# Routing the first expert layer in two passes, the first of them inside attention

## The diff under test

The router of the first expert layer gets the two passes of the second. The block `first_route` is gone. The first 16 of the 24 columns of logits (SOON) are routed inside the attention block: VectorE chooses experts after step N-3, ranks after step N-2, makes the one-hot tables in step N-1, and lists the first table's slots after its last copy of x. These slots are whole ones only, in the order of experts 0 to 7. All 24 columns are completed by VectorE beside slots 0 to 5 of the layer, and the second table holds what is left, experts 7 to 0; so the layer makes 16 loads of weights instead of 8, counting the two made ahead. SP issues the weights of experts 0 and 1 in steps N-2 and N-1, between stores of x. To make room for them, the weights share their SBUF with attention's input ring, and the first route's tiles share that of attention's scratch tiles, through the class `Carve`, which hands out pieces of a flat tile. Slots 0 to 7 of the first layer are now unrolled, so that work can be placed between them.

```diff
-        re = t_.sb("re", [P, RING, H, 2, D])
-        im = t_.sb("im", [P, RING, H, 2, D])
-        q_sb = t_.sb("q", [P, RING, H, 2, D])
-        k_sb = t_.sb("k", [P, RING, H, 2, D])
-        wa = t_.sb("wa", [P, 2, H, 2, D])
-        wb = t_.sb("wb", [P, 2, H, 2, D])
-        ls = t_.sb("ls", [P, 2, H, 2, D])
+        re, im, q_sb, k_sb = (ring[:, :, i].rearrange("p r (h j d) -> p r h j d", h=H, j=2) for i in range(4))
+        pairs_of = arena[:, 0:8 * H * 2 * D].rearrange("p (i z h j d) -> p i z h j d", i=4, z=2, h=H, j=2)
+        wa, wb, ls, tot_l = (pairs_of[:, i] for i in range(4))
+        tot_t = arena[:, 8 * H * 2 * D:].rearrange("p (r h d) -> p r h d", r=RING, h=H)
...
+        counts_in, cells_in = (t_turn["hat", N - 1, 2 * HP - 2 + i] for i in range(2))
+        spare = [ps_t[counts_in % 2][:, 256 * i:256 * i + route.spans[0] * E] for i in range(2)]
+        cells = ps_t[cells_in % 2][:, 0:3 * 32]
...
+                    if m == N - 2:
+                        sp.wait_ge(cleared, 1)
+                        rows = modality.bitcast(I32).rearrange("(i p j z) -> j p i z", p=HALF, j=2, z=2)
+                        for j in range(2):
+                            sp.dma_start(ids[j * HALF:(j + 1) * HALF], rows[j]).then_inc(ids_loaded, 16)
+                    if m >= N - 2:
+                        sp.wait_ge(hats, 4 * (2 * (m - N + 2) + 10))
+                        first_expert(sp, m - N + 2)
...
+                    if m == N - 3:
+                        route.exponent(act, 1, 0, route.spans[0])
...
+                def clear_arena():
+                    dve.wait_ge(grown, N)
+                    dve.wait_ge(shrunk, N)
+                    dve.wait_ge(tan_made, N)
+                    dve.wait_ge(s_full, s_turn["phase", N - 1] + 1)
+                    dve.wait_ge(t_full, t_turn["step", N - 1] + 1)
+                    dve.wait_ge(e_made, 2 * N)
+                    dve.wait_ge(hats, 4 * N)
+                    dve.wait_ge(rest, REST + 1)
+                    nc.vector.memset(code[:], 0.0).then_inc(cleared, 1)
+                    dve.wait_ge(cleared, 1)
+
+                def make_code():
+                    nc.vector.tensor_scalar(const["token"][HALF:P], const["token"][HALF:P], 1.0 - P, None,
+                                            ALU.add).then_inc(moved, 1)
+                    dve.wait_ge(moved, 6)
+                    dve.wait_ge(ids_loaded, 32)
+                    nc.vector.scalar_tensor_tensor(out=code[:], in0=ids[:, :, 0], scalar=Route.BIG,
+                                                   in1=const["token"][:], op0=ALU.mult, op1=ALU.add)\
+                        .then_inc(coded, 1)
+                    dve.wait_ge(coded, 1)
...
+                    if m == N - 1:
+                        route.hots(dve, 1)
...
                     each((exponents,), a[1:])
+                    if m == N - 3:
+                        clear_arena()
+                        route.prepare(dve, nc.vector)
+                        route.choose(dve, 0, route.spans[0], None, False)
+                    if m == N - 2:
+                        route.gates(dve, 1, 0, route.spans[0])
+                        route.spread(dve, 1, True, 0, *spare)
+                        make_code()
+                route.order(dve, table, 0)
                 copy_x(N - 1, 1)
-                dve.wait_ge(rest, REST)
-                nc.vector.tensor_scalar(const["token"][HALF:P], const["token"][HALF:P], 1.0 - P, None,
-                                        ALU.add).then_inc(moved, 1)
...
+                    if m == N - 2:
+                        pe.wait_ge(t_free, counts_in + 1)
+                        route.count_chosen(pe, 1, *spare)
...
                 turn_back(N - 1, 1)
+                pe.wait_ge(t_free, cells_in + 1)
+                route.fill(pe, 1, cells)
...
+        if self.forced:
+            self.then(dve, nc.vector.memset(used, 1.0))
+            if g:
+                self.then(dve, nc.vector.tensor_copy(self.ends[:, 1, 0:E], self.end[0:1, 0]))
...
-def first_route(nc, const, modality, table, prefetch):
...
+SOON = 16
 WHOLE = 8
...
-    STATIC = ((0, 20), (WHOLE, 24))
+    STATIC = ((WHOLE, 20), (WHOLE, 24))
...
+        def within(T):
+            return ps_r[:, 0:T * E]
+
+        def over_all(T):
+            return ps_r[:, 256:256 + T * E]
...
+            return tables[L][0 if isinstance(n, int) and n < WHOLE else 1]
...
+                def load_next(L, k, e, held_by):
+                    sp.wait_ge(w_loaded[k % BUFFERS], 32 * (k // BUFFERS + LOADS[L]))
+                    before = sp.value_load(held_by, min_val=0, max_val=NSLOT)
+                    sp.wait_ge(slot_done, count(before - 1 + BASE[L], credit=2))
+                    sp.sem_inc(granted, 1)
+                    load_expert(sp, weights, k % BUFFERS, e, w1s[L], w2s[L])
...
+                for k in range(2, E):
+                    load_next(0, k, k, tables[0][0]["ends"][0:1, k - 2:k - 1])
+                sp.wait_ge(ready[0], 2)
                 t0 = tables[0][1]
                 ends = [sp.value_load(t0[which][0:1, j:j + 1], min_val=16, max_val=16 * NSLOT)
                         for j in range(DEEP) for which in ("gathers", "scatters")]
-                for k in range(BUFFERS, E):
-                    load(0, t0, k, t0["ends"][0:1, k - 2:k - 1], 0)
-                sp.wait_ge(ready, 1)
+                for k in range(E, 2 * E):
+                    load_next(0, k, 2 * E - 1 - k, t0["ends"][0:1, k - 2:k - 1])
...
+                    if (L, n) == (0, WHOLE - AHEAD):
+                        pool.wait_ge(ready[0], 2)
...
+                    if (L, n) == (0, 0):
+                        first.choose(dve, first.spans[0], first.T, None, True)
+                    if (L, n) == (0, 2):
+                        first.gates(dve, 2, first.spans[0], first.T)
+                        first.spread(dve, 2, False, 1, within(first.T), over_all(first.T))
+                        first.hots(dve, 2)
+                        first.order(dve, tables[0][1], 1)
+                    if (L, n) == (0, 5):
+                        first.lists(dve, 2, tables[0][1], 1, cells, ready[0])
+                        biases(1, slice(WHOLE, NSLOT))
...
+                    if (L, n) == (0, 2):
+                        first.count_chosen(pe, 2, within(first.T), over_all(first.T))
+                    if (L, n) == (0, 5):
+                        first.fill(pe, 2, cells)
...
+        ring = t_.sb("ring", [P, RING, 4, 2 * DX])
+        arena = t_.sb("arena", [P, 8 * 2 * DX + RING * DX])
...
+            "w1": by_buffer[:, :, 0].rearrange("p b (c f) -> p b c f", f=F),
+            "w2": by_buffer[:, :, 1].rearrange("p b (c n) -> p b c n", n=DX),
...
+        hot_tiles = ([carve.sb("row_hot", [P, SOON, P]), None], [carve.sb("slot_hot", [P, SOON, 3, 32]), None])
+        first = Route(nc, carve, Tools(nc, ctx, "r0_"), const, const["logit"], code, NSLOT, (SOON, N // P), hot_tiles,
+                      True)
```

More of the change, by code:

```diff
@@ L864, in __init__ @@
         self.gate = t_.sb("gate", [P, T])
-        self.in_tile = t_.sb("in_tile", [P, E, T])
-        self.going = t_.sb("going", [P, E, T])
-        self.upto = t_.sb("upto", [P, E, T])
+        self.in_tile_all = t_.sb("in_tile", [P, E * T])
+        self.going = [t_.sb(f"going{g}", [P, E, spans[g]]) for g in range(2)]
+        self.upto_all = t_.sb("upto", [P, E * T])
         self.tiles_i = t_.sb("tiles_i", [P, E], I32)
@@ L909, in chunks, with prepare, fit @@
         return range(0, cols, self.CHUNK)
[L911 to L923, removed]
+    def prepare(self, eng, engine):
+        for g in range(2):
+            engine.memset(self.going[g][:], 1.0).then_inc(self.made, 1)
+        engine.memset(self.place[:], self.BIG).then_inc(self.made, 1)
+        eng.wait_ge(self.made, 3)
+        for g in range(2):
+            engine.memset(self.going[g][:, :, 0:1], 0.0).then_inc(self.made, 1)
+    def fit(self, flat, T):
+        return flat[:, 0:self.E * T].rearrange("p (e t) -> p e t", t=T)
     def exponent(self, act, turn, a, b):
@@ L928, in exponent, with count_chosen, fill @@
         self.nc.scalar.activation(self.numer[:, a:b], self.numer[:, a:b], ACT.Exp).then_inc(self.exped, 1)
-    def count_chosen(self, pe, turn):
-        W = self.T * self.E
+    def count_chosen(self, pe, turn, within, over):
+        T = self.spans[turn - 1]
         pe.wait_ge(self.chosen_ready, turn)
[L934 to L939, removed]
+        flat = self.chosen[:, 0:T].rearrange("p t e -> p (t e)")
+        self.nc.tensor.matmul(within, self.const["before"][:], flat, start=True, stop=True)
+        self.nc.tensor.matmul(over, self.const["ones"][:], flat, start=True, stop=True).then_inc(self.ranked, 1)
+    def fill(self, pe, turn, cells):
+        cols = self.spans[turn - 1]
+        hots_before = len(self.chunks(self.spans[0])) if turn > 1 else 0
+        row_hot, slot_hot = self.row_hots[turn - 1], self.slot_hots[turn - 1]
         pe.wait_ge(self.scaled, 2 * turn)
```

(105 more changed lines are left out.)

290 lines of the change are left out of this document (122 added, 168 removed).

## What the kernel has to compute

```python
def attention(q, k, v, a_re, a_im):              # B, H, S, D = 4, 8, 768, 48
    mag = sqrt(a_re**2 + a_im**2)
    scale = minimum(mag, 0.999) / (mag + 1e-6)
    a = (a_re + 1j * a_im) * scale
    S = 0
    for t in range(768):
        S = a[:, :, t, :, None] * S + outer(k[:, :, t], v[:, :, t])
        y[:, :, t] = einsum('bhd,bhde->bhe', q[:, :, t], real(S))
    return y
x = attention(...).transpose(0, 2, 1, 3).reshape(3072, 384)

def moe(x, w_gate, w1, w2, bias=0):              # 8 experts, w1 384x1024, w2 1024x384
    logits = x @ w_gate + bias                   # the second layer: modality_bias[modality_id]
    e = argmax(logits, axis=1)
    gate = softmax(logits)[arange(3072), e]
    return gate[:, None] * (relu(x @ w1[e]) @ w2[e])   # each token through its own expert
out = moe(moe(x, ...), ..., bias=modality_bias[modality_id])
```

## The kernel as it stood

| | |
|---|---|
| time, median of 3 | 976.63 us (975.61 to 978.94) |
| the profiled execution | 971.24 us, span 969.6 us |
| TensorE busy | 860.1 us (89%) |
| VectorE / ScalarE / GpSimd busy | 434.9 / 296.6 / 303.6 us |
| the two expert matmuls, 54 slots in both layers | 302.3 and 287.6 us |
| TensorE busy in 300 to 310, 310 to 320, 320 to 330, 330 to 340 us | 4.66, 0.50, 5.97, 2.20 us |
| VectorE busy in 280 to 290, 290 to 300 us | 3.20, 4.62 us |
| DMA | 102.41 MB, mean 106 GB/s |

### One profiled run, no edit

The page is one execution under the profiler, slowest core; times in us unless marked ns, Lnnn a source line. Parts: engine busy times, 40 slices in busy tenths (PEclk is TensorE's granted clock), DMA queues, the critical chain, the costliest instruction groups (busy, mean ns, idle before and its releaser), DMA issues.

```text
span 969.6 us, 17506 instructions
## 1 busy us (share of the span) xinstructions
PE 860.1 (89%) x6096; PEld 711.5 (73%) x6097; DVE 434.9 (45%) x1075; ACT 296.6 (31%) x472; POOL 303.6 (31%) x338
## 2 busy tenths in 40 slices
PE   1469999989995389999999999996999999999995
PEld 0248788888895377788778887784888887788773
DVE  7679486785934733344334544864180000000000
ACT  6957696877441011111111111111110111111110
POOL 6564736446100123223222322142102222222221
PEclk9869999998998679999999999998999999999998
DMA  9243554723222773241404414045001141014320
GB/s 285 41 128 98 126 124 115 188 51 82 46 63 49 281 258 129 83 156 41 163 32 154 169 40 161 17 143 210 18 18 51 34 172 41 32 32 170 104 97 22
DMA packets 124704, 102.41 MB, mean 106 GB/s; under 512 B 94892, under 2 KB 114388, under 8 KB 124496
## 3 DMA queue, kind: packets, MB, share of 16 engines
q1 hardware_dynamic: 117392, 80.27, 27.5%
q0 software_dynamic: 7232, 21.05, 6.6%
HBM read 82.42 MB, written 20.05 MB: 106 GB/s over the span
## 4 chain that ended last, share of the span: by engine, by line
PE 62%; issue 1%; DMA 1%; POOL 0%; DVE 0%; ACT 0%; POOLq 0%
PE e_ps_h L1619 30%; PE e_ps_y L1628 29%; PE e_ps_x L1607 2%; PE e_ps_t L945 1%; DMA e_x<-x_dram,e_of 1%; POOL out_dram L1433 0%; DVE e_y L1519 0%; ACT e_x_t L1468 0%; PE e_ps_r L935 0%; PE e_ps_r L936 0%; POOL e_of L1414 0%; POOLq L1344 0%; POOLq L1431 0%; POOLq L1411 0%; POOLq L1417 0%
## 5 line engine op out<-in xcount | busy, mean ns | idle before, releaser
L1619 PE MATMUL e_ps_h<-e_x_t,all_w 128*128 128x128 f32 x2592 | 302.3, 277 | 4.1 <-issue 4.1
L1619 PEld LDWEIGHTS e_ps_h<-e_x_t,all_w 128*128 128x128 f32 x2592 | 297.6, 194 | 4.9 <-issue 4.9
L1628 PE MATMUL e_ps_y<-all_w,e_h 128*128 128x384 f32 x864 | 287.6, 486 | 0.0
L1628 PEld LDWEIGHTS e_ps_y<-all_w,e_h 128*128 128x128 f32 x864 | 160.0, 190 | 100.2
L1519 DVE TENSOR_SCALAR e_y<-e_ps_y,all_t_gate 128x384 f32<-128x384 f32 x54 | 33.4, 618 | 397.3 <-PE e_ps_y L1628 394.3
L1479 ACT ACTIVATE e_h<-e_ps_h 128x512 f32<-128x512 f32 x108 | 64.5, 598 | 241.0 <-PE e_ps_h L1619 241.0
L1468 ACT COPY e_x_t<-e_ps_x 128x384 f32<-128x384 f32 x56 | 26.8, 479 | 308.5 <-PE e_ps_x L1607 308.5
L1525 DVE SCALAR_TENSOR_TENSOR e_terms<-e_y,e_wg 128x384 f32<-128x384 f32 x232 | 113.5, 553 | 1.4
L1433 POOL DMA_INDIRECT x_dram<-e_y,e_to x29 | 34.1, 1175 | 196.0 <-DVE e_y L1519 185.7
L1433 POOL DMA_INDIRECT out_dram<-e_y,e_to x25 | 25.5, 1021 | 196.5 <-DVE e_y L1519 194.8
L1418 POOL DMA_INDIRECT e_x<-x_dram,e_of x59 | 63.2, 1072 | 48.5 <-POOL e_of L1414 48.5
(11 more groups left out here) (231 smaller groups left out, 990.9 us busy)
## 6 DMA issues: line engine op xcount, KB each, us to landing
all_w<-in_moe_w_dram SPq DMA_DIRECT2D x26, 1536.0 KB, 10.2
at_re<-in_a_re_dram SPq DMA_DIRECT2D x12, 384.0 KB, 3.9
at_im<-in_a_im_dram SPq DMA_DIRECT2D x12, 384.0 KB, 4.7
at_q<-in_q_dram SPq DMA_DIRECT2D x12, 384.0 KB, 4.9
at_k<-in_k_dram SPq DMA_DIRECT2D x12, 384.0 KB, 5.2
at_vb<-in_v_dram SPq DMA_DIRECT2D x24, 192.0 KB, 3.5
at_vs<-in_v_dram SPq DMA_DIRECT2D x48, 96.0 KB, 3.1
x_dram<-at_x SPq DMA_DIRECT2D x48, 96.0 KB, 2.2
```

Of the source, the lines that this page charges most:

```text
L1619: last = nc.tensor.matmul(ps_h[f // FB][:, f % FB * P:(f % FB + 1) * P], w1_sb[:, b, c, f * P:(f + 1) * P], x_t[:, j % 2, c], start=(c == ...
L1628: last = nc.tensor.matmul(ps_y[j % 2][:, 0:DO], h[:, f], w2_sb[:, b, f], start=(f == 0), stop=(f == FC - 1))
```

## Timing with the edit

Faster: a run takes 1.2% less time than it did.

| | time, us | ratio to the kernel before, 95% interval |
|---|---|---|
| before | 976.1 (974.2 to 978.9, 4 runs) | |
| after | 965.2 (960.6 to 967.0, 4 runs) | 0.988 [0.983, 0.993] |
| profiled executions | 971.24 before, 967.04 after | |

A forecast was written before the change was run, and what follows sets the result against it. The prediction took one serial stretch, routing between attention and the experts while TensorE waits, as the bound. A gain near 24 us, less 8 for held-up attention and 1 for stalls, gives 15: 976.6 becomes about 961 us, range 952 to 969.

The forecast's parts named there:

- The stretch: From attention's last logits to the experts: 28.4 us of routing removed, about 1.5 and 3 us stay, gain capped near 24.
- The hold-up in attention: In attention's last steps: inserted routing chains hold the copies behind them, costing about 5, 2 and 1 us, 8 in all.
- The choosing: In attention, clearing the tables and choosing experts one pair earlier: costs about 2 us.
- The large piece: Gates, ranking and codes, about 7 us of VectorE after the copy at 291.9 us: TensorE loses about 5 us.
- the order: Order of experts, worked before attention's last copy of x: costs about 1 us.
- Weights of experts with a single slot: First pass of the experts: successor's weights land in 10.2 us, just inside a 10.9 us slot; 1 us of stalls.
- The slots of the experts themselves: From the first expert transpose on: TensorE busy without a gap, about 10.9 us a slot; slots stay 29.
- The sum: Whole kernel: 24 - 8 - 1 = 15 us gained, 976.6 becoming about 961 us.

## Review

### Why the prediction of 961 us was right, and where it missed

The forecast was 961 us, range 952 to 969, faster; measured were 965.2 us and, in four further runs, 966.1, against 976.1 to 976.7 before. The main cause is the one it named: the serial stretch between attention and the experts, in which TensorE waited for routing, went from 28.4 us to 3.6. What that gives back inside attention is 8.5 us. The whole gain also hangs on something that the forecast left out, the early issue of the first weights (last point).

- **The stretch.** Forecast: of 28.4 us of routing behind the last logits about 4.5 stay, 1.5 for the lists and 3 for the last store and the end of the block, and the step from the lists to the first transpose keeps its length; a gain near 24. Measured: 3.6 stay, the step behind goes from 7.8 to 7.9 us, a gain of 24.7. The size was right, one term was not what was forecast: the 3.6 us are 2.0 of waiting for the matmuls that fill the table of slots and 1.4 of lists (327.67 to 329.04 us), and the last store lands beside them (2.1 us at the median). With the whole first pass put behind attention, the kernel took 971.6 us and the stretch 19.9, so 8.5 us of what the stretch lost come from the shorter chain of the first pass (16 columns in the place of 24, a simpler order of experts, no block of its own; no run takes these apart), and 16.3 from working it inside attention.
- **The hold-up in attention.** Forecast: 5 us for the piece of gates, ranks and codes, 2 for clearing and choosing one step earlier, 1 for the order of experts, 8 in all. Measured: 8.5 in all, and 0.0 with the pieces taken out of attention, where the last steps took 30.75 us as before. That the total came out near is in part luck, as two misses cancel. The choosing cost 0.6 us and not 2 (the state update of step 10 is 10.8 us later than in the trace of the kernel before, of which 10.2 were there before it), since VectorE had 2.06 us of waiting to fill. From the state update of step 11 to the next logits another 2.0 us are lost, which were not in the sum: TensorE runs at the slow clock behind its wait of 3.9 us, where 16 matmuls take 3.75 us in the place of 1.97. The one-hot tables in that step cost nothing, as VectorE waits 1.88 us for TensorE behind them. The large piece cost 5.0 and the order 0.9, as forecast.
- **Weights of experts with a single slot.** Forecast: 1 us of stalls. Measured: two waits, 0.9 us together. Right.
- **The slots of the experts themselves.** The forecast held TensorE busy without a gap from the first transpose on, and gave the second pass no cost on TensorE, as VectorE does most of it. This step failed: ranks and fill of the second pass stand between TensorE's slots and take 0.5 and 5.5 us. It did not show in full, because the stream was not without gaps: TensorE waits 4.7 and 4.1 us at the change of layers in the kernel before. The wait of 4.1 us stands in all three traces with the old routing and in none of the five with the new one, for a reason that no run shows. Net, the experts take 1.8 us more in one trace and 3.7 in the other.
- **The sum.** By the first traces 24.7 less 8.5 less 1.8 is 14.4 us, near the forecast 15; the second trace of the changed kernel has 12.8. The medians have 10.9 and 10.6. Part of the rest may be chance: step 9 of attention, ahead of any routing in it, was reached anywhere between 276.0 and 286.2 us. With four runs to a median it stays open.
- **The early issue of the weights.** The forecast gave it no term. That was the largest thing it left unsaid: with the weights of experts 0 and 1 issued only after the last store of x, the kernel took 976.6 us, no faster than before the change. In the kernel before, the 28.4 us of routing hid these 6 MB; take the routing away alone and the loads, the store of zeros to the second layer's x and the gathers meet at the start of the experts. The weights' issue inside attention cost nothing there (39.26 us from step 9 to the last logits without it, 39.23 with it).

A rule bears on this last point. The Trainium skill, in "DMA: Bandwidth & Descriptors", section "Issuing engines are not separate DMA queues", says that transfers started by different engines run on the same 16 DMA engines and interleave. The traces agree: the first gather, issued by GpSimd, led to the first transpose 6.0 us later (330.94 to 336.96) in the changed kernel and 6.7 us later (328.45 to 335.14) where SP had issued the 6 MB of weights just before it.

### What to carry to other kernels

A chain of small operations that was moved under busy work is paid for twice: its own engine serves it in order, and the engine that waits for the held results may fall to the slow clock. Look for the slack in front of the very instruction behind the insertion (2.06 us here hid most of a 2.7 us piece; a 6.8 us piece cost 5.0), and do not count on a better place later in the same stage: with the large piece moved behind the masks of the next step, the kernel took 966.1 us, no less than before the move. And when a serial stretch is shortened, list what had been hiding under it. Here it was 6 MB of loads, and without moving them ahead nothing of the gain was left.

### What the runs showed of the hardware

- The same instructions took different times from run to run. In one trace of eight, two sums of VectorE took 4.1 us while GpSimd's last two products took 2.13 us each; in all seven others the sums took 6.1, and the products beside them 1.8 one after the other. The Trainium skill, "SBUF — State Buffer", section "Who interferes with whom", says that a VectorE instruction with two inputs in SBUF contends with a GpSimd instruction that reads SBUF, and that the order of issue decides who blocks. The sums have two such inputs, and their longer time beside undisturbed products agrees.
- Those 2 us become 5 by way of TensorE: where the sums were short it waited 0.33 and 0.52 us for them, where they were long 5.40 us, and its granted clock from 8 to 16 us after their start was 0.86 in place of 1.00.
- Step 9 of attention was reached 8 us apart in two runs of one kernel (276.0 and 284.1 us): 5 of them are the sums, 3 were there earlier. From step 9 on three traces agree within 0.2 us. A trace is worth more cut at an event than taken from its start.
- A store of 4.6 MB of zeros took 15.6 us to land at the start of the experts and 23.1 us behind 6 MB of weights, and the wait for it reached TensorE in the third slot as 5.3 us plus 2.1 us of slow clock (7.61 us for 48 matmuls that take 5.52 elsewhere).
